# Attention, softplus-gated feed-forward and routed experts in one kernel: double buffers for q, k and v, a new slab schedule, and local scores issued between the two groups of local value products

## The diff under test

The buffers of raw q and k and of the pooled v rows are doubled, and the waits follow. Ten slabs instead of twelve fit beside the attention; four are loaded and split in it, six more are loaded near its end, and the last six into a buffer of their own after it. Twelve slabs are split in the first feed-forward block, ScalarE's part between the copy of g and the logarithm. GpSimd normalises before it sums v. VectorE reduces the last turned chunk before it adds the first local group up, and ScalarE takes the pooled exp before the last copy of turned probabilities. TensorE computes the local scores of pair p+1 in period p, between the two groups of local value products.

```diff
@@ -109,7 +109,7 @@
-        NWA = 12
+        NWA = 10
         SLAB = 4 * DM
         early = ExitStack()
         xT = alloc(early, "xT", [P, NK * N])
@@ -125,7 +125,7 @@
         ppool = alloc(att, "ppool", [QB, NQB, SD + 1])
         pT = alloc(att, "pT", [KD, 2, GRP * P])
         vwin = alloc(att, "vwin", [KWIN, 2, LT, 2, D])
-        vdraw = alloc(att, "vdraw", [KD, 2, 2, FACT, D])
+        vdraw = alloc(att, "vdraw", [KD, 2, 2, 2, FACT, D])
         vd = alloc(att, "vd", [KD, 2, 2, 2, D])
         od = alloc(att, "od", [P, 2, SD])
         lmax = alloc(att, "lmax", [P, 2, LT])
@@ -135,13 +135,16 @@
         psum_ = alloc(att, "psum_", [QB, 2, NQB])
         prec = alloc(att, "prec", [QB, 2, NQB])
-        qraw = alloc(att, "qraw", [P, NCH, ROW, 2, D])
-        kraw = alloc(att, "kraw", [P, NCH, ROW, 2, D])
+        qraw = alloc(att, "qraw", [P, 2, NCH, ROW, 2, D])
+        kraw = alloc(att, "kraw", [P, 2, NCH, ROW, 2, D])
         qz = alloc(att, "qz", [P, 2, 2, S // SUB, 2, SUB])
         kT = alloc(att, "kT", [P, 2, 2, S])
         qdz = alloc(att, "qdz", [P, 2, 2, 2 * SD])
         kd = alloc(att, "kd", [P, 2, 2, SD])
         att.close()
+        late = ExitStack()
+        WBraw = alloc(late, "WBraw", [P, (NF - NWA) * SLAB])
+        late.close()
         WB = alloc(early, "WB", [P, (NF - NWA) * SLAB], F32R)
         xh = alloc(early, "xh", [P, NK, TB], F32R)
         xl = alloc(early, "xl", [P, NK, TB], F32R)
@@ -226,7 +229,8 @@
         def raw_part(j, which):
-            return Wraw[:, ds(j * SLAB + (which * 2 + 1) * DM, DM)]
+            t, jj = (Wraw, j) if j < NWA else (WBraw, j - NWA)
+            return t[:, ds(jj * SLAB + (which * 2 + 1) * DM, DM)]
         def e_part(slab, which, part):
@@ -234,7 +238,18 @@
         TURN_BANK, PT_BANK, POOL_BANK, LOC_BANK = 2, 3, 5, 6
         FIRST_TURN = ((5, 6, 7), (1, 2, 3))
-        SLAB_HI, SLAB_LO = 1, 2
+        IN_ATT = 4
+        LOAD_SLAB = (2, 4, 6, 8, 12, 12, 13, 13, 14, 14)
+
+        def slabs_loaded(p):
+            return [j for j in range(NWA) if LOAD_SLAB[j] == p]
+
+        def slabs_hi(p):
+            return [j for j in range(IN_ATT) if LOAD_SLAB[j] + 1 == p]
+
+        def slabs_lo(p):
+            return [j for j in range(IN_ATT) if LOAD_SLAB[j] + 2 == p]
+
         SPLIT_X = 14
         def turning(p):
@@ -247,10 +262,11 @@
         later_clear = sem("later_clear")
         masked = sem("masked")
         small_in = sem("small_in")
-        raw_in = [sem("q_in"), sem("k_in")]
+        raw_in = [[sem("q_in0"), sem("q_in1")], [sem("k_in0"), sem("k_in1")]]
         vwin_in = [sem("vwin_in0"), sem("vwin_in1")]
-        vdraw_in = sem("vdraw_in")
-        wraw_in = [sem("wraw_in0"), sem("wraw_in1")]
+        vdraw_in = [sem("vdraw_in0"), sem("vdraw_in1")]
+        NWIN = 8
+        wraw_in = [sem("wraw_in%d" % n) for n in range(NWIN)]
         w_hi = sem("w_hi")
         w_lo = sem("w_lo")
         turned = sem("turned")
@@ -383,11 +399,11 @@
             def load_raw(g, is_k):
                 raw, src = (kraw, k) if is_k else (qraw, q)
-                wait(sp, turned, 6 * g - 6 + 3 * is_k + 3 if g else 0)
+                wait(sp, turned, 6 * (g - 2) + 3 * is_k + 3 if g >= 2 else 0)
                 for s in range(2):
                     for h in range(2):
-                        sp.dma_start(raw[s * D:(s + 1) * D, :, :, h, :].rearrange("p c r d -> p (c r) d"),
-                                     rows_of(src, g, s, h)).then_inc(raw_in[is_k], 16)
+                        sp.dma_start(raw[s * D:(s + 1) * D, g % 2, :, :, h, :].rearrange("p c r d -> p (c r) d"),
+                                     rows_of(src, g, s, h)).then_inc(raw_in[is_k][g % 2], 16)
             def load_windows(p):
                 wait(sp, pv, 3 * p - 3)
@@ -397,36 +413,38 @@
                                  ).then_inc(vwin_in[p % 2], 16)
             def load_pooled(p):
-                wait(sp, vsum, p)
-                sp.dma_start(vdraw[:, :, :, :, :].rearrange("p h c r d -> p (h c) (r d)"), pooled_rows(p)
-                             ).then_inc(vdraw_in, 16)
-
-            def load_slab(j, dst_in, dst_out, s):
-                sp.dma_start(dst_in.rearrange("p (kk n) -> p kk n", kk=NK), win_v[:, :, ds(j * P, P)]).then_inc(s, 16)
-                sp.dma_start(dst_out, w_out[ds(j * P, P), :]).then_inc(s, 16)
+                wait(sp, vsum, p - 1)
+                sp.dma_start(vdraw[:, p % 2, :, :, :, :].rearrange("p h c r d -> p (h c) (r d)"), pooled_rows(p)
+                             ).then_inc(vdraw_in[p % 2], 16)
+
+            def load_slab(j):
+                s = wraw_in[j % NWIN]
+                wait(sp, w_hi, j - NWIN + 1)
+                sp.dma_start(raw_part(j, 0).rearrange("p (kk n) -> p kk n", kk=NK), win_v[:, :, ds(j * P, P)]
+                             ).then_inc(s, 16)
+                sp.dma_start(raw_part(j, 1), w_out[ds(j * P, P), :]).then_inc(s, 16)
             load_raw(0, 0)
             load_raw(0, 1)
+            load_raw(1, 0)
             load_pooled(0)
             load_windows(0)
-            load_small()
-            load_raw(1, 0)
             load_raw(1, 1)
             for p in range(NPAIR):
                 if p:
                     load_windows(p)
+                if p // 2 + 2 < NQUAD:
+                    load_raw(p // 2 + 2, p % 2)
                 if p + 1 < NPAIR:
                     load_pooled(p + 1)
-                if p < NWA:
-                    wait(sp, w_hi, p - 1)
-                    load_slab(p, raw_part(p, 0), raw_part(p, 1), wraw_in[p % 2])
-                if p // 2 + 2 < NQUAD:
-                    load_raw(p // 2 + 2, p % 2)
+                if p == 1:
+                    load_small()
+                for j in slabs_loaded(p):
+                    load_slab(j)
             sp.wait_ge(x_out, 3 * NPAIR)
             for j in range(NWA, NF):
-                sp.wait_ge(w_lo, j)
-                load_slab(j, yrow[:, 0, :], yrow[:, 1, :], wraw_in[j % 2])
+                load_slab(j)
             def store_rows(i):
                 sp.wait_ge(y_out, NS * i + NS)
@@ -493,9 +511,9 @@
                 pool.memset(qz[h * D:(h + 1) * D, 1, :, :, 1 - h, :], 0.0).then_inc(later_clear, 1)
             def sum_v(p):
-                pool.wait_ge(vdraw_in, 16 * p + 16)
+                pool.wait_ge(vdraw_in[p % 2], 16 * (p // 2) + 16)
                 wait(pool, pv, 3 * p - 5)
-                rows = vdraw[:, :, :, :, :].rearrange("p h c r d -> p (h c) r d")
+                rows = vdraw[:, p % 2, :, :, :, :].rearrange("p h c r d -> p (h c) r d")
                 pool.tensor_tensor(rows[:, :, 0:2, :], rows[:, :, 0:2, :], rows[:, :, 2:4, :], ALU.add
                                    ).then_inc(vpair, 1)
                 pool.wait_ge(vpair, p + 1)
@@ -508,8 +526,10 @@
                 for e in range(2):
                     if e:
-                        pool.wait_ge(vsum, p + 1)
-                        wait(pool, w_lo, min(p - SLAB_LO + 1, NWA))
+                        wait(pool, vsum, p)
+                        wait(pool, w_lo, sum(len(slabs_lo(n)) for n in range(p)))
+                        if p == SPLIT_X + 1:
+                            pool.wait_ge(x_lo, NK)
                     pr = slice(e * 2 * SUB, (e + 1) * 2 * SUB)
                     last = pool.tensor_tensor(
                         pwin[pr, p % 2, :, OFF[e]:OFF[e] + LW], ploc[pr, :, 0:LW],
@@ -523,18 +543,18 @@
                                    prec[:, p % 2, :].unsqueeze(2).to_broadcast([QB, NQB, SD]), ALU.mult
                                    ).then_inc(pool_normed, 1)
-            def split_lo(j, src_in, src_out):
+            def split_lo(j):
                 pool.wait_ge(w_hi, j + 1)
-                for which, src in enumerate((src_in, src_out)):
-                    last = pool.tensor_tensor(w_part(j, which, 1), src, w_part(j, which, 0).bitcast(F32), ALU.subtract)
+                for which in range(2):
+                    last = pool.tensor_tensor(w_part(j, which, 1), raw_part(j, which), w_part(j, which, 0).bitcast(F32), ALU.subtract)
                 last.then_inc(w_lo, 1)
             def period(p):
-                sum_v(p)
-                if 0 <= p - SLAB_LO < NWA:
-                    split_lo(p - SLAB_LO, raw_part(p - SLAB_LO, 0), raw_part(p - SLAB_LO, 1))
                 normalise_local(p)
                 normalise_pooled(p)
+                sum_v(p)
+                for j in slabs_lo(p):
+                    split_lo(j)
             def x_part_lo(i):
                 for kk in range(NK):
@@ -547,8 +567,8 @@
                 period(p)
                 if p == SPLIT_X:
                     x_part_lo(0)
-            for j in range(NWA, NF):
-                split_lo(j, yrow[:, 0, :], yrow[:, 1, :])
+            for j in range(IN_ATT, NF):
+                split_lo(j)
             with pool.Fori(1, NTB) as i:
                 x_part_lo(i)
@@ -664,10 +684,10 @@
                 wait(act, x_out, 3 * p - 3)
```

(47 more changed lines are left out.)

## The program it belongs to

```python
def _attn_ref(q, k, v):                     # (4, 8, 576, 64)
    q_d, k_d, v_d = (mean over groups of 4 positions)
    out_d = softmax(scale * q_d @ k_d.T) @ v_d       # pooled, 144 x 144
    out_up = np.repeat(out_d, 4, axis=2)
    mask = np.abs(pos[:, None] - pos[None, :]) < 4
    out_local = softmax(where(mask, scale * q @ k.T, -1e9)) @ v
    return out_up + out_local

x = attn_out.transpose(0, 2, 1, 3).reshape(2304, 512)
h = x @ w_in                                # 512 x 2048
g = h * np.tanh(softplus(h))
x = g @ w_out                               # 2048 x 512
# then: top-1 of 8 experts, relu(x @ w1[e]) @ w2[e], times the gate
```

## Baseline

| | before |
|---|---|
| median time | 877.6 us |
| the profiled execution | 878.46 us, span 876.7 us |
| TensorE busy | 817.0 us (93%) |
| VectorE busy | 438.0 us (50%) |
| ScalarE busy | 382.7 us (44%) |
| GpSimd busy | 190.7 us (22%) |
| DMA | 51.43 MB, mean 59 GB/s |

### Its profile

One profiled execution on the slowest core, in us unless ns is written; L12 is line 12 of the kernel. 1 busy time (PEld: TensorE's weight loads), 2 busy tenths in 40 slices (PEclk: granted clock), 3 DMA queues, 4 the chain that ended last, 5 costly groups with the idle time before them and its releaser, 6 DMA issues.

```text
span 876.7 us, 15753 instructions
## 1 busy us (share of the span) xinstructions
PE 817.0 (93%) x5245; PEld 709.2 (81%) x5246; DVE 438.0 (50%) x898; ACT 382.7 (44%) x751; POOL 190.7 (22%) x208
## 2 busy tenths in 40 slices
PE   4888887899999999999999999997899999999994
PEld 3777776789899889989989988985678888888883
DVE  5677766476565555555556546587541111111110
ACT  2657756455544553453454445571242222222221
POOL 3558777421200100020020020002211111111110
PEclk9969988999999999999999999998899999999998
DMA  9988997111010000000000001220521111111110
GB/s 145 194 157 181 181 189 109 53 30 43 1 37 1 1 36 0 0 36 0 0 0 36 0 0 59 74 97 36 180 85 36 48 36 48 39 43 44 40 36 15
DMA packets 87664, 51.43 MB, mean 59 GB/s; under 512 B 63937, under 2 KB 76737, under 8 KB 87617
## 3 DMA queue, kind: packets, MB, share of 16 engines
q1 hardware_dynamic: 84496, 40.87, 22.3%
q0 software_dynamic: 3120, 9.96, 3.4%
HBM read 41.38 MB, written 9.70 MB: 58 GB/s over the span
## 4 chain that ended last, share of the span: by engine, by line
PE 78%; POOL 5%; SPq 4%; DVE 4%; DMA 3%; issue 3%; ACT 2%; DVEq 0%; POOLq 0%; ACTq 0%
PE ps L1417 8%; PE ps L1527 8%; PE ps L1529 8%; PE ps L1528 8%; PE ps L1418 7%; PE ps L1419 7%; PE ps L1380 7%; PE ps L1385 7%; PE ps L1379 7%; SPq L389 2%; DMA vdraw<-in_v_dram 2%; PE ps L1550 2%; PE ps L1434 1%; PE ps L1261 1%; POOL WA L529 1%
## 5 line engine op out<-in xcount | busy, mean ns | idle before, releaser
L729 ACT ACTIVATE Eb<-ps 128x384 f32<-128x384 f32 x96 | 47.2, 492 | 141.5 <-PE ps L1385 141.4
L1040 DVE TENSOR_SCALAR Tb<-Eb 128x384 f32<-128x384 f32 x96 | 35.4, 369 | 131.6 <-ACT Eb L729 131.6
L1379 PE MATMUL ps<-xh,WA 128*128 128x384 f32 x288 | 97.0, 337 | 0.8 <-DVE xT L944 0.8
L1380 PE MATMUL ps<-xh,WA 128*128 128x384 f32 x288 | 97.7, 339 | 0.0
L1417 PE MATMUL ps<-WA,gh 128*128 128x512 f32 x216 | 86.8, 402 | 1.3 <-DVE gl L991 1.3
L542 POOL TENSOR_TENSOR xl<-xT,xh 128x384 fp32r<-128x384 f32 x24 | 26.7, 1145 | 280.4 <-ACT xh L701 280.4
L1419 PE MATMUL ps<-WA,gl 128*128 128x512 f32 x216 | 85.4, 395 | 0.0
L1418 PE MATMUL ps<-WA,gh 128*128 128x512 f32 x216 | 85.2, 394 | 0.0
L738 ACT ACTIVATE Rb<-Tb 128x384 f32<-128x384 f32 x96 | 50.5, 526 | 60.9 <-DVE Tb L1042 60.9
L1222 DVE TENSOR_TENSOR hTl<-ps,hTh 128x1024 fp32r<-128x1024 f32 x19 | 23.3, 1225 | 96.5 <-ACT hTh L792 96.5
L1050 DVE TENSOR_TENSOR Eb<-Eb,Rb 128x384 f32<-128x384 f32 x96 | 53.7, 560 | 32.6 <-ACT Rb L740 32.6
(11 more groups left out here) (229 smaller groups left out, 1784.3 us busy)
## 6 DMA issues: line engine op xcount, KB each, us to landing
wsraw<-in_moe_w_dram SPq DMA_DIRECT2D x32, 256.0 KB, 3.7
qraw<-in_q_dram SPq DMA_DIRECT2D x32, 144.0 KB, 4.6
kraw<-in_k_dram SPq DMA_DIRECT2D x32, 144.0 KB, 4.6
vdraw<-in_v_dram SPq DMA_DIRECT2D x16, 288.0 KB
y_rows<-yrow SPq DMA_DIRECT2D x6, 768.0 KB, 3.6
vwin<-in_v_dram SPq DMA_DIRECT2D x32, 122.5 KB
Wraw<-in_moe_w_in_dram SPq DMA_DIRECT2D x12, 256.0 KB, 4.7
Wraw<-in_moe_w_out_dram SPq DMA_DIRECT2D x12, 256.0 KB, 6.2
```

The costliest lines, as they stand in the source:

```text
L1379: pe.matmul(dst, hi, xh[:, kk, :], start=(kk == 0), stop=False)
L1380: pe.matmul(dst, lo, xh[:, kk, :], start=False, stop=False)
```

## On the chip

The kernel now needs 1.0% less time.

The changed kernel takes 869.84 us (864.73 to 874.33 over 18 runs) beside 879.05 us of the kernel before in the same jobs: ratio 0.9897, 95% interval 0.9875 to 0.9919. It is faster by about 9 us, where 20 were forecast: the time lies inside the forecast's range, but less than half of the gain came. The profiled executions are single ones and differ by less than the medians (span 876.7 us before, 871.0 us after), so the traces show where the time goes and the medians say how much.

A forecast was written before the change was run, and what follows sets the result against it. The prediction took a chain through GpSimd, not TensorE, to pace the attention stage. From 877.6 us it took 21 us (15 idle, 6 clock) and added 1 us for moved splits: 857.6, predicted as 858 us, range 846 to 871.

The forecast's parts named there:

- GpSimd's chain: Attention stage: v load 5.21 us, sum 1.27, slab low part 2.47, normalisation 0.91 set the pace, not TensorE.
- The early local scores: Attention stage: the change has the next local scores ready a piece of a period sooner; no separate size given.
- The term for the clock: Attention stage: of about 12 us lost to a TensorE clock below full, 6 us come back.
- The term for idle time: Attention stage: of about 24 us of idle TensorE, 15 us come back, as the softmax loop stays in series.
- its case against the change: Attention transfers at 148 GB/s already set the pace, half of 20 us moved splits stalls TensorE: about 887 us; slower 0.07.
- the forecast's two terms: Attention stage: 15 us of idle TensorE and 6 us of clock come back, 21 us together.
- The charge for the first feed-forward block: First feed-forward block: eight slab splits move in, with ScalarE's copy in its softplus chain; costs 1 us.

## Looking back

### Why the direction was right and the gain was half

**The main cause of the gain is a pair of edits that bring nothing, or next to it, alone.** Buffers, GpSimd's queue and slab schedule without the new order gave a ratio of 0.9973 (0.9936 to 1.001); the new order without them gave 1.0004 (0.9975 to 1.0033); both together 0.9897 (0.9875 to 0.9919), about 9 us. TensorE had two gates per period. The first is GpSimd's normalised pooled probabilities, late because the load of v, its sum and a slab's split stood ahead of them. The second is ScalarE's copy of the turned probabilities before the second group of value products. From 40 to 140 us TensorE stood 6.0 and 5.2 us at them before the change. With the order alone it stood 13.1 us at the first; with the rest alone 11.1 us at the second; with both, 4.0 us at the first and none that is listed at the second.

**The main cause of the missing half is the transfers of the stage, which the forecast had put at nothing.** With six slabs requested after the attention's own transfers instead of before its end the kernel took 864.0 us, some 6 us less than as changed, and with most bytes of q and k left out 859.1 us, some 9 us less.

**That GpSimd's chain set the pace was right, but it was not the only thing that did.** The forecast read the chain of v load, sum, slab split and normalisation as the pace, and gave the whole gain to its removal. The wait of GpSimd for v did fall from 15.0 to 0.6 us. Yet with that done and the local scores at their old place the kernel took 877.5 us. The early local scores, which the forecast mentioned in half a sentence without a price, were a condition for nearly all of the gain. How much of it they bring by themselves is less sure: the change also has ScalarE take the pooled exp, 0.56 us, ahead of the copy at the second gate, and with the old order on TensorE each stop there was some 0.5 us longer than before the change (11.1 us in 11 against 5.2 us in 10). By that estimate up to 5 us of what the early scores brought makes good what this edit costs without them, and no run separates the two.

**The term for the clock came near.** The forecast gave it 6 us. Up to the first product of the feed-forward TensorE's busy time fell from 129.7 to 125.3 us for the same 1,718 matmul instructions, which is 4.4 us.

**The term for idle time was the step that failed.** It was put at 15 us of some 24, and 4.3 us came back (33.4 to 29.1 us of idle up to the same product). The forecast named the loop of softmax steps that stays in series as its reason for 15, but took the figure from no row.

The first thing that held the rest is transfers. The forecast priced them only in its case against the change, and as if they could but cancel the gain altogether; in the sum they stood at nothing. Yet the row of the kernel before already had a DMA share of 0.96 from 20 to 115 us, and the changed kernel has 1.11. With the six slabs of periods 12 to 14 requested in period 15 the ratio was 0.9826 (0.9776 to 0.9876). A load of windows of v had been late behind these slabs, TensorE had stood 3.7 us for windows in all, 2.5 us of it at 139 us, and the granted clock had been 0.57 between 140 and 160 us, the mean of a stretch partly at 1.2 and partly at 2.4 GHz; with the slabs later it was 1.00 there. Leaving out most bytes of q and k from the third group on gave a ratio of 0.9792 (0.9738 to 0.9847). Splitting the slabs a period later, with the same bytes, gave 871.7 us, ratio 0.9895 (0.9862 to 0.9929), no better than as changed: ScalarE's waits for slabs went, and TensorE's for windows rose from 3.7 to 10.7 us in the profiled execution. So it is the backlog of transfers, and not ScalarE's place in its queue, that costs.

Whether the backlog is one of bytes or of requests stays open. SyncE makes every request of the stage, one after the other. In the changed kernel it was making requests for about 120 of the 134 us from 20 us to the first product of the feed-forward, against about 101 of 143 us before. In the chain from 114 to 144 us the request of the late window came right behind four requests for slabs. With most bytes of q and k left out it made as many requests, 144, in about 80 of 121 us. That run shortens both the transfers and the requests, and no run separates them.

The DMA share by itself does not say how much the engines could still take. The changed kernel without the new order on TensorE moved the same 160 GB/s from 60 to 120 us with the same requests at a share of 0.77, where the changed kernel has 1.12. Nor do the sizes of packets explain the high share: of 76,840 packets up to 180 us, 62,608 are under 512 B, and before the change it was 62,545 of 75,497. The Trainium skill, "DMA: Bandwidth & Descriptors", section "Specifications", gives 512 B as the least transfer for the full rate; no run here varied the size of a packet by itself, so none can show it.

The second is the engines' own loop. With most bytes of q and k left out the DMA share from 60 to 120 us was 0.50 and the clock 1.00, and a period still took 7.6 us, with TensorE busy 55.5 of 60 us. The feed-forward began at 141.2 us there, 21.9 us sooner than before the change, about the 21 us that the forecast's two terms came to. But it is other time: 11.8 us of it are clock (129.7 to 117.9 us of busy time) and 10.1 us are idle (33.4 to 23.3 us). So even with the transfers relieved, 5 of the 15 us of idle stayed away, and the agreement of the sum with that run is luck.

**The charge for the first feed-forward block was too small.** It was 1 us. From its first product to its first value product the feed-forward took 13.3 us before and 15.9 us after. In the kernels with late slabs and with fewer bytes, where the clock was full, it was 14.5 us, so 1.2 us are the splits' cost in the chain, about as charged, and 1.4 us are the fall of the clock after the stop at 139 us, which lasts into the feed-forward. From there to the first value product of the next block it took 56.8 us before and 58.6 us after, with TensorE busy throughout and the mean clock at 0.97 instead of 1.00: another 1.8 us of clock, behind the stop of 2.5 us before the first value product. From the first product to the end the profiled executions took 713.7 us before and 716.6 us after, 3 us more.

Between the run with late slabs and the one with fewer bytes the ratios differ by 0.0034, some 3 us, which lies within their intervals; which transfer costs how much was not separated, and neither was the effect of each buffer.

### What to carry to other kernels

Where an engine has two gates in one period, price a change at both: taking away one wait only sends the engine sooner to the next, and an edit that measures nothing alone can be half of one that pays. Before counting idle time as recoverable, ask what the transfers of the same stretch allow: look at who waits for them, at how long they take to land and at how busy the queue that requests them is, and not at the DMA share alone. Give each bulk load a place where nothing small waits behind it. Compare busy and idle time over equal work, counted in instructions, and not from a fixed time on. A wait that is put down to an in-order engine's copy can be a transfer two instructions ahead of it.

### What the runs showed of the hardware

Several of VectorE's operations on SBUF alone were stretched while GpSimd ran its subtraction, and the one that reads an operand from PSUM was not. The timeline of the changed kernel in the first block, where the slab splits were moved to:

```profile
165.43 2.85 POOL L549 TENSOR_TENSOR WA<-Wraw,WA 128x512 fp32r<-128x512 f32 x2 [8.81 <-ACT WA L690]
165.45 1.68 DVE L1057 SCALAR_TENSOR_TENSOR Tb<-Eb,Tb 128x384 f32<-128x384 f32 x1
...
167.17 0.56 DVE L1062 TENSOR_TENSOR Eb<-Tb,ps 128x384 f32<-128x384 f32 x1
...
169.21 0.56 DVE L1057 SCALAR_TENSOR_TENSOR Tb<-Eb,Tb 128x384 f32<-128x384 f32 x1
```

The same instruction took 1.68 us beside GpSimd and 0.56 us alone; the product with the PSUM operand took 0.56 us with GpSimd still at work. In the changed kernel TensorE waited 2.5 us for the first value product's operand, against 1.3 us before, and this instruction, stretched by 1.1 us, is in that chain. It is not only operations with two operands in SBUF: line 1055, which reads one, took 1.44 us at 172.19 us beside GpSimd and 0.35 us alone. The Trainium skill, "SBUF — State Buffer", section "SBUF: two separate sides", has VectorE operations with two SBUF inputs and GpSimd take one port pair in turns, each for its whole instruction. By that rule VectorE's operation here waits for the first of GpSimd's two subtractions, 1.4 us each; the trace agrees roughly, with 1.1 us more than alone.

The granted clock fell after some stops of TensorE and not after others of the same length. In the changed kernel a stop of 3.25 us ended at 88.65 us, and in rows of 2 us the clock was 0.50 from 90 to 92 us; a stop of 2.46 us ended at 139.54 us, and it was 0.50 from 142 to 156 us, though TensorE was busy in all of it. A stop of 2.46 us before the first value product was followed by 0.50 from 172 to 174 us in the changed kernel, and by 1.00 from 160 to 180 us in the kernel with late slabs. That kernel, without the stop at 139 us, stayed at 1.00 from 120 to 160 us, but it had 0.83 from 40 to 60 us, where the changed kernel had 1.00. Where a fall comes differs from kernel to kernel, and the length of the last stop alone does not tell it.
